# A wait split in two: the second token product waits for each tile of the first product's result on its own

## The chip, the cores and the metric

The kernel runs on one core of one Trainium2 chip. The metric is the device time of one execution in microseconds (us); of several executions the median is given. The engines are PE (TensorE, matmuls; PEld is its weight load), DVE (VectorE), ACT (ScalarE), POOL (GpSimd) and SP (SyncE, which here only issues DMAs).

## The reference

Four batches go through a gated linear recurrence ("attention"), a token and channel mixer, and a gated feed-forward layer. The part around the change is the token mixing of the second one. The shapes are batch 4, sequence 768, model width 384, token width 256.

```python
def _moe_ref(x, w_tok1, w_tok2, w_ch1, w_ch2):
    xt = x.transpose(0, 2, 1)                       # batch, 384, 768
    h = np.maximum(xt @ w_tok1, 0.0) @ w_tok2       # 768 -> 256 -> 768
    u = x + h.transpose(0, 2, 1)
    h2 = np.maximum(u @ w_ch1, 0.0) @ w_ch2         # 384 -> 1536 -> 384
    return (u + h2).astype(np.float32)
```

## The kernel before

Every fp32 operand of a large product is split into a top and a low part (`_hl`, top and low; the trace writes `_h` and `_l`), and a product is made of three matmuls: top by top, top by low, low by top. `product` at line 507 issues them, so most matmuls of the trace stand at L507. All big matmuls have 384 columns.

For each batch `b` the function `tokens(b)` on PE does two things. First, the first token product: `TK` = 2 tiles j of 128 token-hidden rows, each of 18 matmuls into its own PSUM bank (3 and 4), and a signal `h1_ps` after each. ACT turns each bank into the top part `h1_hl[0]` (L825, signal `h1_hi`), DVE makes the low part `h1_hl[1]` from the bank and the top part (L1063, signal `h1_lo`). Both engines do tile 0, then tile 1. PE is still at work on the product's tile 1 when tile 0 is turned.

Second, the second token product: six output tiles i, each of 384 tokens by 128 channels, in the banks 0, 1, 2, 3, 4, 0. An output tile begins with three transposes of `x_full` (L600, 128 columns each), which put x into the bank. Then come the matmuls whose stationary operand is the top part of h1: two for j = 0 and two for j = 1 (moving operands `w_tok2` top and low). Then come those whose stationary operand is the low part: one for j = 0, one for j = 1. ACT and DVE turn the bank into the two parts of u (L832, L1071), and PE goes on with the channel products (`channels1`, `channels2`), between which the attention of the next batch is placed.

In the trace the operands of a row read "out<-moving,stationary", and both w_tok1 and w_tok2 are named `w_tok`, both h1 and h2 `h`. `bank<-w_tok_h,h_h` and `bank<-w_tok_l,h_h` are the matmuls with a top part of h1 as stationary operand; `bank<-w_tok_h,h_l` those with a low part.

The order on every engine is written out by hand in the code. A wait that stands ahead of a matmul is carried by its weight load. PE's four batches are written out; ACT, DVE, POOL and SP loop over the batches 1 and 2. In batch 0 ACT and DVE also split pieces of the channel weights between the tiles of this stage (L761, L1000).

Of the kernel before, what the change touches and what calls it, by code (L numbers as in the profile page):

```python
# [36 lines left out]
def build(nc, q, k, v, f_logit, q_t, k_t, f_t, v_rows, w_tok1, w_tok2, w_ch1, w_ch2, w_in, conv_w, w_out, out):  # L37
# [8 lines left out]
    TK = w_tok1.shape[1] // P  # L46
# [16 lines left out]
    with ctx:  # L63
# [141 lines left out]
        def wait(eng, s, n):  # L205

            if not isinstance(n, int) or n > 0:
                eng.wait_ge(s, n)
# [44 lines left out]
        def is_first(b):  # L253
            return isinstance(b, int) and b == 0
# [248 lines left out]
        def _(pe):  # L503
            def product(dst, stationary, moving, start, stop, parts_=PASSES, **kw):

                for n, (a, c) in enumerate(parts_):
                    mm = pe.matmul(dst, stationary(a), moving(c), start=start and n == 0,  # L507
                                   stop=stop and n == len(parts_) - 1, **kw)
                return mm
# [62 lines left out]
            def tokens(b):  # L572
                if not is_first(b):
                    wait(pe, x_ready, b + 1)
                wait(pe, h2_lo, NIT * b)
                pe.wait_ge(even_lo, 1)
                for j in range(TK):
                    if is_first(b) and j:
                        slot(0, "count", 0)
                    for c in range(NCH):  # L580
                        if is_first(b) and j == 0:
                            wait(pe, x_lo, c + 1)
                        mm = product(mix[TOK1_BANK[j]][:, 0:DM], lambda a: w_tok1_hl[a][:, c, j * P:(j + 1) * P],
                                     lambda a: x_hl[a][:, c, :], c == 0, c == NCH - 1)
                    mm.then_inc(h1_ps, 1)

                if is_first(b):
                    wait(pe, x_ready, 1)
                pe.wait_ge(odd_lo, 1)
                for i in range(NU):  # L590
                    half, d = divmod(i, KD)
                    dst = mix[TOK2_BANK[i]]
                    if i < KD:
                        wait(pe, z_part, NU * b)
                    if i in (3, 4):
                        wait(pe, h1_lo, TK * b + i - 2)
                    if i == 5:
                        wait(pe, u_lo, NU * b + 1)
                    for c in range(HCH):
                        pe.matmul(dst[:, c * P:(c + 1) * P], x_full[:, half * HCH + c, d * P:(d + 1) * P],  # L600
                                  ident[:, :], start=c == 0, stop=False, is_transpose=True, skip_group_check=True)
                    for parts, ready in ((TOPS_STATIONARY, h1_hi), (LOWS_STATIONARY, h1_lo)):
                        wait(pe, ready, TK * (b + 1))
                        for j in range(TK):
                            mm = product(dst[:, 0:HALF], lambda a: h1_hl[a][:, j, d * P:(d + 1) * P],
                                         lambda a: w_tok2_hl[a][:, j, half * HALF:(half + 1) * HALF],
                                         False, parts is LOWS_STATIONARY and j == TK - 1, parts, skip_group_check=True)
                    mm.then_inc(u_ps, 1)
# [38 lines left out]
            def mixed(b, nxt):  # L647
                tokens(b)
                for n in range(NIT):
                    channels1(b, n)  # L650
                    if nxt is not None:
                        for stage_ in SLOTS[n]:
                            slot(nxt, *stage_)
                    if n:
                        channels2(b, n - 1)
                channels2(b, NIT - 1)
# [563 lines left out]
```

## Time and profile before

| | |
|---|---|
| median of 3 runs | 679.65 us (679.3, 679.65, 681.35) |
| the profiled execution | 679.24 us, its span 677.4 us |
| mean granted TensorE clock | 0.998 |
| busy time of PE / DVE / ACT / POOL | 656.4 / 385.7 / 242.8 / 141.8 us |

The span runs from the first to the last instruction; 1.84 us lie around it. Engines are busy side by side, so busy times do not add up to the span. The matmuls' ends are modelled: a matmul of 384 columns has a duration of 0.33 us while the next one starts 0.17 us after it. What matters is the distance from start to start.

### The profile page before, as it was taken

The page shows a single profiled execution, that of the slowest core. Times are in us where ns is not written, and L with a number is a line of the kernel's source. Part 1 is how long each engine was busy: PE and PEld are TensorE (multiplying, and loading weights), DVE is VectorE, ACT ScalarE, POOL GpSimd, SP SyncE. Part 2 cuts the span into 40 slices and gives each one's busy share as a digit, 9 for nine tenths or more (in the row PEclk, how much of TensorE's full clock was granted, in tenths as well). Part 3 has the DMA queues.
Part 4 walks back from the last instruction along what each step waited for, and adds up shares of the span by engine and source line. Part 5 has one row for each costly group of instructions (what it writes and reads, how often), then busy time and mean ns, then how long its engine had stood idle before and what let it go on. Part 6 is the DMA issues. An engine that isn't in the chain of part 4 may idle for free.

```text
span 677.4 us, 13053 instructions
## 1 busy us (share of the span) xinstructions
PE 656.4 (97%) x5120; PEld 635.8 (94%) x5120; DVE 385.7 (57%) x545; ACT 242.8 (36%) x506; POOL 141.8 (21%) x131
## 2 busy tenths in 40 slices
PE   3999999999999999999999999999999999999995
PEld 2889999999999999999999999999999999999995
DVE  8868756414644733445562321312986876876874
ACT  3754433313234322323342221211443543443532
POOL 5631232401322232122251234070020000000000
PEclk9999999999999999999999999999999999999999
DMA  6774422105121210512110364030023203200101
GB/s 175 199 191 144 125 60 83 36 1 165 36 72 54 65 37 29 147 48 71 47 49 35 102 233 154 2 117 0 1 71 140 71 0 140 71 1 17 54 1 70
DMA packets 51787, 52.74 MB, mean 78 GB/s; under 512 B 4272, under 2 KB 46512, under 8 KB 51728
## 3 DMA queue, kind: packets, MB, share of 16 engines
q1 hardware_dynamic: 50816, 48.78, 23.5%
q0 software_dynamic: 912, 3.16, 1.6%
q8 instruction: 40, 0.66, 0.4%
q14 instruction: 19, 0.16, 0.1%
HBM read 37.76 MB, written 14.16 MB: 77 GB/s over the span
## 4 chain that ended last, share of the span: by engine, by line
PE 93%; DVE 3%; ACT 1%; issue 1%; DMA 1%; POOL 0%; DVEq 0%; SPq 0%; ACTq 0%; POOLq 0%
PE bank L507 81%; PE bank L527 4%; PE bank L557 3%; PE bank L564 2%; PE bank L546 2%; PE bank L536 1%; PE bank L600 1%; DMA f_raw<-in_f_t 1%; DVE conv_acc L1166 1%; DVE p_sb L946 0%; ACT h_h L825 0%; DVE g_sb L1144 0%; ACT g_h L924 0%; ACT gate L903 0%; POOL k_raw L451 0%
## 5 line engine op out<-in xcount | busy, mean ns | idle before, releaser
L1077 DVE SCALAR_TENSOR_TENSOR h_l<-bank,h_h 128x384 fp32r<-128x384 f32 x96 | 52.4, 550 | 166.6 <-ACT h_h L843 166.6
L843 ACT ACTIVATE h_h<-bank 128x384 fp32r<-128x384 f32 x96 | 47.2, 491 | 190.7 <-PE bank L507 190.7
L507 PE MATMUL bank<-h_h,w_ch_h 128*128 128x384 f32 x288 | 100.4, 349 | 0.0
L507 PE MATMUL bank<-h_h,w_ch_l 128*128 128x384 f32 x288 | 96.6, 335 | 0.0
L507 PE MATMUL bank<-u_h,w_ch_l 128*128 128x384 f32 x288 | 96.4, 335 | 0.0
L507 PE MATMUL bank<-u_h,w_ch_h 128*128 128x384 f32 x288 | 96.2, 334 | 0.0
L507 PE MATMUL bank<-u_l,w_ch_h 128*128 128x384 f32 x288 | 96.2, 334 | 0.0
L447 POOL TENSOR_TENSOR q_sc<-q_raw,p_sb 128x512 f32<-128x512 f32 x24 | 30.9, 1286 | 175.1 <-DVE p_sb L946 172.2
L1166 DVE SCALAR_TENSOR_TENSOR conv_acc<-h_sb,conv_sb,conv_acc 128x768 f32<-128x768 f32 x64 | 65.8, 1029 | 2.3
L507 PE MATMUL bank<-w_out_h,g_h 128*128 128x384 f32 x192 | 64.3, 335 | 1.6 <-ACT g_h L924 1.6
L507 PE MATMUL bank<-h_l,w_ch_h 128*128 128x384 f32 x288 | 65.4, 334 | 0.0
L507 PE MATMUL bank<-w_out_l,g_h 128*128 128x384 f32 x192 | 64.1, 334 | 0.0
L507 PE MATMUL bank<-z_h,w_in_l 128*128 128x384 f32 x192 | 64.1, 334 | 0.0
L507 PE MATMUL bank<-z_h,w_in_h 128*128 128x384 f32 x192 | 64.1, 334 | 0.0
L507 PE MATMUL bank<-z_l,w_in_h 128*128 128x384 f32 x192 | 64.1, 334 | 0.0
L507 PEld LDWEIGHTS bank<-h_h,w_ch_h 128*128 128x128 f32 x288 | 54.0, 188 | 2.4
L507 PEld LDWEIGHTS bank<-h_h,w_ch_l 128*128 128x128 f32 x288 | 54.2, 188 | 0.0
L507 PEld LDWEIGHTS bank<-u_h,w_ch_l 128*128 128x128 f32 x288 | 54.1, 188 | 0.0
L507 PEld LDWEIGHTS bank<-u_h,w_ch_h 128*128 128x128 f32 x288 | 54.1, 188 | 0.0
L507 PEld LDWEIGHTS bank<-u_l,w_ch_h 128*128 128x128 f32 x288 | 54.1, 188 | 0.0
L903 ACT ACTIVATE gate<-conv_acc 128x768 f32<-128x768 f32 x32 | 27.1, 848 | 72.3 <-DVE conv_acc L1166 72.3
L507 PEld LDWEIGHTS bank<-h_l,w_ch_h 128*128 128x128 f32 x288 | 51.2, 188 | 0.2
(109 smaller groups left out, 1183.3 us busy)
## 6 DMA issues: line engine op xcount, KB each, us to landing
f_raw<-in_f_t SPq DMA_DIRECT2D x48, 96.0 KB, 2.6
q_raw<-in_q_t SPq DMA_DIRECT2D x48, 96.0 KB, 2.5
k_raw<-in_k_t SPq DMA_DIRECT2D x48, 96.0 KB, 2.5
v_nat<-in_v_rows SPq DMA_DIRECT2D x24, 192.0 KB, 2.6
stage<-in_moe_w_ch SPq DMA_DIRECT2D x6, 768.0 KB, 5.2
z_scratch_h<-stage SPq DMA_DIRECT2D x24, 192.0 KB, 1.9
z_scratch_l<-z_out SPq DMA_DIRECT2D x24, 192.0 KB, 1.9
z_h<-z_scratch_h SPq DMA_DIRECT2D x4, 1152.0 KB, 6.2
```

Of the source, the lines that this page charges most:

```text
L447: pool.tensor_tensor(q_of(b, c)[:, :, :], q_raw[c % 2][:, :, :], p_of(b, c)[:, :, :], ALU.mult).then_inc(q_scaled, 1)
L507: mm = pe.matmul(dst, stationary(a), moving(c), start=start and n == 0, stop=stop and n == len(parts_) - 1, **kw)
L527: mm = pe.matmul(dst[:, p * P:(p + 1) * P], k[rows, p, :], q[rows, p, :], start=True, stop=True)
L536: mm = pe.transpose(at0[:, p * P:(p + 1) * P], k[:, p, :], ident[:, :])
L546: mm = pe.matmul(kv_bank(b)[rows, p * D:(p + 1) * D], k_row[:, p, rows], v_nat[c % 2][:, i * D:(i + 1) * D], start=True, stop=True)
L557: mm = pe.matmul(dst[rows, i * D:(i + 1) * D], scored[i % 2][:, i // 2, rows], v_nat[c % 2][:, i * D:(i + 1) * D], start=i == 0, stop=c == ...
L564: mm = pe.matmul(dst[rows, p * 2 * D:(p + 1) * 2 * D], q[:, p, rows], state_blocks[:, p, :], start=False, stop=True, skip_group_check=True)
L600: pe.matmul(dst[:, c * P:(c + 1) * P], x_full[:, half * HCH + c, d * P:(d + 1) * P], ident[:, :], start=c == 0, stop=False, is_transpose=T ...
L843: act.activation(h2_hl[0][n % 2][:, :], mix[3 + n % 2][:, 0:HALF], ACT.Relu).then_inc(h2_hi, 1)
L903: act.activation(gate[f % 2][:, :], conv_acc[f % 2][:, :], ACT.Sigmoid).then_inc(gates, 1)
L1077: dve.scalar_tensor_tensor(h2_hl[1][n % 2][:, :], mix[3 + n % 2][:, 0:HALF], 0.0, h2_hl[0][n % 2][:, :].bitcast(F32), ALU.max, ALU.subtrac ...
L1166: dve.scalar_tensor_tensor(acc[:, :], h[:, tap:tap + S], conv_sb[:, f, tap:tap + 1], acc[:, :], ALU.mult, ALU.add).then_inc(conv_step, 1)
```

## The change

`tokens(b)` waits, for every output tile, for both tiles of h1 (the value `TK * (b + 1)`) ahead of the group of matmuls with the top part, and once more ahead of the group with the low part. The changed kernel waits inside each group, for tile j alone (the value `TK * b + j + 1`) ahead of the matmuls of that j.

```diff
                     for parts, ready in ((TOPS_STATIONARY, h1_hi), (LOWS_STATIONARY, h1_lo)):
-                        wait(pe, ready, TK * (b + 1))
                         for j in range(TK):
+                            wait(pe, ready, TK * b + j + 1)
                             mm = product(dst[:, 0:HALF], lambda a: h1_hl[a][:, j, d * P:(d + 1) * P],
                                          lambda a: w_tok2_hl[a][:, j, half * HALF:(half + 1) * HALF],
                                          False, parts is LOWS_STATIONARY and j == TK - 1, parts, skip_group_check=True)
```

The instructions and their order stay the same on all engines. What differs is which of PE's instructions carry a wait. PE before, the first two output tiles of the first batch's second token product (three transposes, then four matmuls with the top part of h1 and two with the low part):

```order
L600 MATMUL bank<-ident,x_full 128x128 [waits odd_lo,x_ready]
L600 MATMUL bank<-ident,x_full 128x128 x2
L507 MATMUL bank<-w_tok_h,h_h 128x384 [waits h1_hi]
L507 MATMUL bank<-w_tok_l,h_h 128x384
L507 MATMUL bank<-w_tok_h,h_h 128x384
L507 MATMUL bank<-w_tok_l,h_h 128x384
L507 MATMUL bank<-w_tok_h,h_l 128x384 [waits h1_lo]
L507 MATMUL bank<-w_tok_h,h_l 128x384
L600 MATMUL bank<-ident,x_full 128x128 x3
```

The same place in the changed kernel:

```order
L600 MATMUL bank<-ident,x_full 128x128 [waits odd_lo,x_ready]
L600 MATMUL bank<-ident,x_full 128x128 x2
L507 MATMUL bank<-w_tok_h,h_h 128x384 [waits h1_hi]
L507 MATMUL bank<-w_tok_l,h_h 128x384
L507 MATMUL bank<-w_tok_h,h_h 128x384 [waits h1_hi]
L507 MATMUL bank<-w_tok_l,h_h 128x384
L507 MATMUL bank<-w_tok_h,h_l 128x384 [waits h1_lo] x2
L600 MATMUL bank<-ident,x_full 128x128 x3
```

The third matmul with a top part and the second with a low part now carry a wait of their own; the first of each group waits for tile 0 alone. The other tiles change in the same way: 24 output tiles, two more waits in each, and every matmul of these has at most one.

## Rows read from the trace of the kernel before

**Rows 1.** The page's first part: busy time, share of the span, instructions.

```profile
PE 656.4 (97%) x5120; PEld 635.8 (94%) x5120; DVE 385.7 (57%) x545; ACT 242.8 (36%) x506; POOL 141.8 (21%) x131
```

**Rows 2.** The chain that ended last, by engine, as shares of the span.

```profile
PE 93%; DVE 3%; ACT 1%; issue 1%; DMA 1%; POOL 0%; DVEq 0%; SPq 0%; ACTq 0%; POOLq 0%
```

**Rows 3.** Waits of PE and PEld from 38 us on: total us, times, longest.

```profile
PE bank L507 <- ACT g_h L924: 1.6, 1, 1.6
PE bank L507 <- ACT h_h L825: 1.1, 4, 0.3
...
PEld bank L507 <- ACT h_h L825: 2.0, 4, 0.6
```

**Rows 4.** The chain in order of time, two stretches: start, us, what.

```profile
45.03 0.50 ACT h_h L825
...
393.72 82.20 PE bank L507 x474
...
481.72 179.17 PE bank L507 x1032
```

**Rows 5.** Timeline of the fourth batch, end of tokens 1, tiles 1 and 2: start, us, engine.

```profile
385.71 0.49 PE L600 MATMUL bank<-ident,x_full 128*128 128x128 f32 x3
385.97 0.49 ACT L825 ACTIVATE h_h<-bank 128x384 fp32r<-128x384 f32 x1 [2.63 <-PE bank L507]
386.49 0.56 DVE L1063 SCALAR_TENSOR_TENSOR h_l<-bank,h_h 128x384 fp32r<-128x384 f32 x1 [2.56 <-ACT h_h L825]
386.51 0.19 PEld L507 LDWEIGHTS bank<-w_tok_h,h_h 128*128 128x128 f32 x1 [0.55 <-ACT h_h L825]
...
386.62 0.19 PEld L507 LDWEIGHTS bank<-w_tok_l,h_h 128*128 128x128 f32 x1
386.80 0.34 PE L507 MATMUL bank<-w_tok_l,h_h 128*128 128x384 f32 x1
...
387.67 0.49 PE L600 MATMUL bank<-ident,x_full 128*128 128x128 f32 x3
387.89 0.19 PEld L507 LDWEIGHTS bank<-w_tok_h,h_h 128*128 128x128 f32 x1
...
388.17 0.34 PE L507 MATMUL bank<-w_tok_l,h_h 128*128 128x384 f32 x1
...
388.52 0.34 PE L507 MATMUL bank<-w_tok_l,h_h 128*128 128x384 f32 x1
...
388.70 0.51 PE L507 MATMUL bank<-w_tok_h,h_l 128*128 128x384 f32 x2
```

**Rows 6.** Timeline of the first batch, the same place.

```profile
44.83 0.49 PE L600 MATMUL bank<-ident,x_full 128*128 128x128 f32 x3
...
45.57 0.19 PEld L507 LDWEIGHTS bank<-w_tok_h,h_h 128*128 128x128 f32 x1 [0.49 <-ACT h_h L825]
...
46.73 0.49 PE L600 MATMUL bank<-ident,x_full 128*128 128x128 f32 x3
```

**Rows 7.** Timeline: a weight load released by DVE, in the gated stage.

```profile
480.71 0.95 DVE L1150 TENSOR_TENSOR g_l<-g_sb,g_h 128x768 fp32r<-128x768 f32 x1
...
481.72 0.19 PEld L507 LDWEIGHTS bank<-w_out_h,g_l 128*128 128x128 f32 x1 [0.59 <-DVE g_l L1150]
```

**Rows 8.** Timeline: a weight load released by DVE shortly after its turn, second batch.

```profile
152.04 0.06 DVE L1058 MEMSET mark<- 128x1 f32 x1 [1.44 <-issue]
...
152.15 0.19 PEld L507 LDWEIGHTS bank<-x_h,w_tok_h 128*128 128x128 f32 x1 [0.17 <-DVE mark L1058]
...
152.26 0.19 PEld L507 LDWEIGHTS bank<-x_l,w_tok_h 128*128 128x128 f32 x1
```

**Rows 9.** The matmuls with low parts, all: ns min/median/max, first and last start.

```profile
L507 PE MATMUL bank<-w_tok_h,h_l x48: 334/338/343, 46.4 to 394.4; 128*128 128x384 f32 x48
```

**Rows 10.** Timeline of the first batch where the channel products begin.

```profile
51.88 1.01 DVE L1071 TENSOR_TENSOR u_l<-bank,u_h 128x384 fp32r<-128x384 f32 x2
...
53.51 0.19 PEld L507 LDWEIGHTS bank<-u_h,w_ch_h 128*128 128x128 f32 x1
```

## The prediction

> **What bounds the kernel now.** I read the page's totals first, then the chain, then PE's waits, then the timeline around the change. PE is busy for 97% of the span [rows 1] and holds 93% of the chain that ended last [rows 2]. The chain runs on PE without a break over long stretches: 474 matmuls in 82.20 us behind the fourth batch's token stage, 1032 in 179.17 us in the gated part [rows 4]. So a microsecond taken out of PE's program is a microsecond less at the end, unless PE then meets something late.
>
> From 38 us on PE waits in few places, and four of these waits are those that the change touches: PE's weight load waits for ACT's `h_h` of L825 for 2.0 us in total, once per batch [rows 3]. The same wait is in the chain, as ACT's 0.50 us at 45.03 [rows 4]. Rows 5 show one of them from near. In the fourth batch the three transposes of output tile 1 start at 385.71. In output tile 2, where nothing is late, the first load with a part of h1 starts 0.22 us behind the transposes (387.67 to 387.89). In tile 1 it would therefore start at 385.93, but starts at 386.51: ACT works on the second tile of h1 from 385.97 to 386.46, and the load follows 0.05 us later. PE stands still for 0.58 us there. In the first batch it is 45.57 less (44.83 + 0.22), or 0.52 us [rows 6]; the length of an output tile agrees, 1.90 us there (46.73 less 44.83) and 1.96 us in the fourth against 1.38 us for an undisturbed one (388.70 plus two distances of 0.175, less 387.67) [rows 5, 6].
>
> **What the change does to this.** While PE waits for tile 1 of h1, tile 0 has long been done in both parts; the two matmuls of the top part of j = 0 could run. The change lets them. Step by step in the fourth batch, from rows 5:
>
> 1. The loads of the two matmuls of j = 0 start at 385.93 and 0.11 us later, and the second matmul starts at 385.71 + 0.50 = 386.21. Both stand in the old gap. Two matmuls of 384 columns are two distances of 0.175 us (388.17 to 388.52), so 0.35 us of PE's work moves into the gap.
> 2. The first load of j = 1 still waits for ACT, which was released by the first product and not by anything that moves. It starts at 386.51, as the first load does now, and the second 0.11 us later (386.62), its matmul at 386.80. The part of the stall that is left is 386.51 less 386.21, 0.30 us.
> 3. The low part of j = 0 follows: its load at 386.80, its matmul at 386.97. It needs the low part of tile 0 only, ready long ago.
> 4. The load of the low part of j = 1 would start with that matmul, at 386.97. DVE makes this part from 386.49 to 387.05. From the end of a DVE instruction to a load that waits for it pass 0.05 us (152.04 + 0.06 to 152.15) [rows 8] or 0.06 us (480.71 + 0.95 to 481.72) [rows 7]. So the load starts at 387.10: here is a **new wait of 0.13 us**. Before, this load came 0.35 us later and found the part ready.
> 5. A load that was late is followed by the next one 0.11 us later and not 0.17, in both places where I see it (386.51 to 386.62 in rows 5, 152.15 to 152.26 in rows 8), since no matmul holds it up. The next load, of tile 2's first transpose, is then at 387.21 and the transpose at 387.39 in place of 387.67.
>
> The gain is 0.28 us: 0.35 moved into the gap, less 0.07 for the new wait (0.13 less the 0.06 that a late load wins back). In the other three batches ACT is done some 0.06 us sooner after the transposes, but DVE follows ACT by the same distance, and the steps from the release on are the same; so 0.28 in each. **The sum: 4 x 0.28 = 1.12 us.**
>
> The bounds. If the new wait costs nothing, the gain is 4 x 0.35 = 1.40. If the load behind a late one comes a full 0.17 later, all 0.13 is lost, and the gain is 4 x 0.22 = 0.88. I take the middle value, since two rows show the distance of 0.11.
>
> The Trainium skill, "TensorE: Matmul & The Clock Gate", section "Architectural detail: the array is 16× 32×32, not 1× 128×128", says that a matmul can begin before its weight load is complete. By this rule the load of 0.11 us behind the wait in step 4 would be hidden, and the sum would be 1.40 us. In both places of step 5 the trace has the next load 0.11 us behind the late one, so I keep 1.12.
>
> The 48 added waits (two in each of 24 output tiles) are carried by weight loads that are there already; in each order list above every such matmul has one wait at most. Eight of them are in the first output tiles, priced above. The other 40 find their tile ready. Their price is that of a satisfied wait: the first low-part matmul of a tile carries one today, and comes 0.18 us behind the matmul before (388.52 to 388.70) where matmuls without a wait come at 0.175. All 48 matmuls with low parts, half of them with a wait, last 334 to 343 ns [rows 9]; one behind a late load lasts 0.44. So I put nothing for it; at 0.005 us each it would be 0.2 us.
>
> **What is late next.** In the rest of a token stage the banks are free: the only wait with little room is in the first batch, where DVE also splits channel weights. `channels1` of the first tile waits for u's fourth low part, which ends at 51.88 + 1.01 = 52.89; its load is at 53.51 [rows 10] and comes to 53.23. Room of 0.34 us is left; a load there would be late only if the whole stage came forward by more than 0.6. The weight split itself lies beside PE's work. Between batches PE waits 0.17 us for DVE's mark [rows 8], which DVE sets after the last channel tile that PE itself gave it, so it comes forward with PE. The same holds for the two waits in the gated part (1.6 us for `g_h` at the end [rows 3] and the one in rows 7): what they wait for comes from PE's own products. So the gain goes through to the end.
>
> The profiled execution took 679.24 us; less 1.12 that is 678.12. The median of the runs is 679.65, 0.4 us above; less 1.12 it is 678.53. I take 678.3 between the two.
>
> **The rivals.**
>
> - *The new wait is free.* Gain 1.40 us, about 678.0. It speaks for it that only 0.13 us is missing; against it, rows 8, where the load behind one that is late by 0.17 comes 0.11 after it. Chance 0.10. The rule of the Trainium skill, "TensorE: Matmul & The Clock Gate", that is named above would give this case.
> - *Nothing is gained.* A late load stands behind another (steps 2 and 4), and if the restart of PE costs as much as the two matmuls bring, tile 2 starts where it did: 679.2 to 679.7. For this the new wait would have to cost 0.35 us per batch in place of 0.07, five times what rows 8 show. Chance 0.05.
> - *Slower: a wait stops a weight load from running ahead.* PE loads weights while the matmul before still runs. If a wait, even one that is satisfied, held the load back until that matmul has gone, each of the 40 satisfied new waits would cost the load's 0.11 us: 4.4 us, less 1.12, so 3.3 us slower, about 682.8. It is slower than before from 0.028 us per wait, and measurably from 0.08. Against it stand rows 9 and the 0.18 of rows 5. Chance 0.03.
> - *The whole stall goes.* Only if PE's loads of other tiles could pass the waiting one: 3 x 0.52 + 0.58 = 2.14 us, about 677.4. The order of the matmuls is unchanged, so I see no way to it. Chance 0.02.
>
> **How the numbers follow.** The forecast has 0.80. Its own bounds are 0.88 to 1.40 us of gain, which from 679.24 to 679.65 make 677.8 to 678.8. One of three runs of before lay 1.7 us above the median, so the median of a few runs can lie high by some tenths or, seldom, a microsecond. The range of 677.4 to 680.0 takes in the free wait and the case of no gain, and leaves out the slower rival. A change of less than 0.3% (2.04 us) can't be told from none in this kernel; the forecast is 0.16%. Faster by more than that: 0.08, for the last rival and scatter; slower: 0.04; within: 0.88.
>
> **What the changed kernel's profile would show.** The two matmuls of j = 0 start 0.2 us behind the transposes in all four first output tiles; the wait of PEld for ACT's L825 falls from 2.0 us to about 0.9 (three of 0.22 and one of 0.28, behind loads that end at 45.35 and 386.23); a new wait of PEld for DVE's L1063 appears four times with about 0.12 each; from the first transposes of output tile 1 to those of tile 2 it is 1.61 to 1.68 us in place of 1.90 to 1.96; all other output tiles stay at 1.38. The prediction is wrong if those tiles grow (the third rival), if the low part's load is late by more than 0.2, or if PE stands still somewhere in the first batch's channel products where it did not before.

## The result, and the profile after

The changed kernel took 678.88 us (median of 22 runs), the kernel before 681.08 us in the runs beside them: a ratio of 0.9977, 95% interval 0.9968 to 0.9986. That is a gain of 1.6 us, between 1.0 and 2.2. It is real, though below the 0.3% that the prediction held to be the least that can be told from none. The ratio is that of the means (680.81 and 679.23 us); the medians differ by 2.2 and the fastest executions (679.19 and 677.97) by 1.22. The forecast of 678.3 us lay 0.6 us under the median and in its range; against the 681.08 of these runs the same 1.12 us would have given 679.96.

The profiled execution of the changed kernel has a longer span than the one of before, 679.4 us against 677.4. The reason lies ahead of all that was changed. The first matmul of the first token product starts at 38.12 us in the profile of before and at 41.29 in this one. From there to the end of the span it is 639.28 us before (677.4 less 38.12) and 638.11 after: 1.17 us less. I use this distance below and call it **the stretch**. The view gives the span to 0.1 us, so every stretch is good to 0.05 us either way.

PE's waits in the changed kernel from 38 us on, of the weight loads (total us, times, longest):

```profile
PEld bank L507 <- ACT g_h L924: 2.3, 2, 1.9
...
PEld bank L507 <- ACT h_h L825: 0.9, 4, 0.3
```

The wait for ACT's L825 fell from 2.0 us [rows 3] to 0.9; the one at the end of the kernel stayed. The timeline of the changed kernel, first batch and then fourth, at the places of [rows 6] and [rows 5]:

```profile
47.98 0.49 PE L600 MATMUL bank<-ident,x_full 128*128 128x128 f32 x3
...
48.72 0.19 PEld L507 LDWEIGHTS bank<-w_tok_h,h_h 128*128 128x128 f32 x1 [0.22 <-ACT h_h L825]
...
49.60 0.49 PE L600 MATMUL bank<-ident,x_full 128*128 128x128 f32 x3
...
387.92 0.49 PE L600 MATMUL bank<-ident,x_full 128*128 128x128 f32 x3
388.14 0.19 PEld L507 LDWEIGHTS bank<-w_tok_h,h_h 128*128 128x128 f32 x1
...
388.25 0.19 PEld L507 LDWEIGHTS bank<-w_tok_l,h_h 128*128 128x128 f32 x1
388.42 0.33 PE L507 MATMUL bank<-w_tok_l,h_h 128*128 128x384 f32 x1
388.70 0.56 DVE L1063 SCALAR_TENSOR_TENSOR h_l<-bank,h_h 128x384 fp32r<-128x384 f32 x1 [2.56 <-ACT h_h L825]
388.72 0.19 PEld L507 LDWEIGHTS bank<-w_tok_h,h_h 128*128 128x128 f32 x1 [0.28 <-ACT h_h L825]
388.72 0.44 PE L507 MATMUL bank<-w_tok_h,h_h 128*128 128x384 f32 x1
...
389.00 0.49 PEld L507 LDWEIGHTS bank<-w_tok_h,h_l 128*128 128x128 f32 x2
389.18 0.58 PE L507 MATMUL bank<-w_tok_h,h_l 128*128 128x384 f32 x2
389.44 0.40 PEld L600 LDWEIGHTS bank<-ident,x_full 128*128 128x128 f32 x3
389.59 0.38 PE L600 MATMUL bank<-ident,x_full 128*128 128x128 f32 x2
```

In the fourth batch the first load for j = 0 starts 0.22 us behind the transposes, where before the first load came after 0.80. The first load of j = 1 waits for ACT, 0.28 us where the load of before waited 0.55 [rows 5]. The next tile's transposes come after 1.67 us (387.92 to 389.59); before it was 1.96. The new wait for DVE does not stand in the list of waits: the weight load idles only 0.11 us for it (389.19 to 389.30), and no view here lists an idle time under 0.15. The timeline puts the two low-part loads together in one row, and the wait shows in that row's length: 0.36 us in the trace of before (387.15 to 387.51) and 0.49 here, so the second load comes 0.13 later.

In the first batch the same tile is 1.62 us long (47.98 to 49.60). Before it was 1.90 [rows 6]. The gain in this tile is 0.28 us in each batch, 1.12 in all. Behind the first token matmul the list of PE's waits has no new entry, so nothing came late by 0.15 us or more in the first batch's channel products.

### The profile page after: what moved, and what is told of

The parts are those of the page before. It is cut to its first block, busy times and chain, and to the rows that moved or that the text cites. A ratio compares the mean times of both kernels' runs of the same rounds, so it can differ in the third digit from the quotient of the medians.

```text
span 679.4 us, 13053 instructions
## 1 busy us (share of the span) xinstructions
PE 659.9 (97%) x5120; PEld 638.5 (94%) x5120; DVE 385.6 (57%) x545; ACT 242.6 (36%) x506; POOL 141.8 (21%) x131
## 4 chain that ended last, share of the span: by engine, by line
PE 94%; DVE 2%; ACT 1%; issue 1%; SPq 1%; DMA 0%; DVEq 0%; ACTq 0%
PE bank L507 80%; PE bank L527 4%; PE bank L557 3%; PE bank L564 2%; PE bank L546 2%; PE bank L536 2%; PE bank L600 1%; SPq L288 1%; DVE conv_acc L1166 1%; DMA f_raw<-in_f_t 0%; DVE g_sb L1144 0%; ACT g_h L924 0%; ACT gate L903 0%; ACT x_full L754 0%; DVE p_sb L946 0%
```

## The experiments

The quantities are the length of output tile 1 (from its first transpose to that of output tile 2) in the first batch, and the stretch, the span less the start of the first token matmul. Where output tile 2's transposes are moved, the two tiles are taken together; they last 3.27 us before and 2.99 in the changed kernel. Each row is one profiled execution. The diffs of the first three edits are against the kernel before, the later ones against the changed kernel.

| kernel | first token matmul, us | span, us | stretch, us | tile 1, us |
|---|---|---|---|---|
| before | 38.12 | 677.4 | 639.28 | 1.90 |
| before again | 40.05 | 679.6 | 639.55 | 1.89 |
| the 48 waits alone | 41.23 | 680.6 | 639.37 | 1.89 |
| low part's wait alone | 38.53 | 677.9 | 639.37 | 1.89 |
| top part's wait alone | 38.35 | 677.2 | 638.85 | 1.79 |
| the change | 41.29 | 679.4 | 638.11 | 1.62 |
| the change again | 39.29 | 677.3 | 638.01 | 1.62 |
| order by j | 39.43 | 677.6 | 638.17 | 1.62 |
| transposes between | 40.04 | 678.1 | 638.06 | tiles 1 and 2: 2.95 |
| transposes first | 38.54 | 675.6 | 637.06 | tiles 1 and 2: 2.74 |
| transposes first, again | 42.53 | 679.5 | 636.97 | tiles 1 and 2: 2.74 |

**The kernel before, once more, unchanged.** No edit.

> The kernel before once more, unchanged, for the scatter of the first 40 us. Theory: the total differs from run to run by 1 to 3 us, and all of it lies ahead of the first matmul of the first token product (38.1 us in the first profile of before); from there to the last instruction it is 639.3 us within 0.1. Rival: the stretch behind it varies too, by half a microsecond or more.

The first token matmul starts 1.9 us later than in the first profile, the stretch is 0.27 us longer (0.2 to 0.3, as the spans are rounded). So the scatter of the total comes almost wholly from the first 40 us, and two stretches of one kernel can differ by 0.2 us or more, where I expected 0.1. Over all eleven profiles the first token matmul starts between 38.12 and 42.53 us; what makes it late is in the last section.

**The 48 waits alone.** The price of a wait that is satisfied.

```diff
-                        wait(pe, ready, TK * (b + 1))
                         for j in range(TK):
+                            wait(pe, ready, TK * (b + 1))
```

> The waits of the kernel before, for both tiles of h1, stand inside the loop over j: the same 48 additional waits as in the change, none of which can let anything start earlier. My theory (a satisfied wait on a weight load is free): output tile 1 lasts 1.89, 1.89, 1.89, 1.95 us in the four batches from its first transpose to the next tile's, the others 1.38 to 1.40, and from the first matmul of the first token product to the last instruction it is 639.3 us, as before. The rival (a wait keeps the weight load from running ahead, 0.11 us each): output tiles 2 to 6 last 1.6 us, and the stretch is 644 us or more.

Output tile 1, 2 and 3 of the first batch, in its timeline:

```profile
47.93 0.49 PE L600 MATMUL bank<-ident,x_full 128*128 128x128 f32 x3
...
49.82 0.49 PE L600 MATMUL bank<-ident,x_full 128*128 128x128 f32 x3
...
51.20 0.49 PE L600 MATMUL bank<-ident,x_full 128*128 128x128 f32 x3
```

1.89 and 1.38 us, as before. The stretch of 639.37 lies between the two of before. The rival of a load that can't run ahead is out: it asked for 1.6 us in place of 1.38.

**The low part's wait alone.**

```diff
-                        wait(pe, ready, TK * (b + 1))
                         for j in range(TK):
+                            wait(pe, ready, TK * b + j + 1 if parts is LOWS_STATIONARY else TK * (b + 1))
```

> Only the wait for the low part is per tile; the top group still waits for both tiles. Theory: nothing changes, since before the change both low tiles are ready when their loads come (0.10 us after DVE's end at the least): output tile 1 lasts 1.89 us (1.95 in the last batch), and the stretch from the first token matmul to the end is 639.3 us. Rival (each half of the edit brings its share): 1.75 us.

Nothing changed: tile 1 has 1.89 us, the stretch 639.37, inside the two of before.

**The top part's wait alone.**

```diff
-                        wait(pe, ready, TK * (b + 1))
                         for j in range(TK):
+                            wait(pe, ready, TK * b + j + 1 if parts is TOPS_STATIONARY else TK * (b + 1))
```

> Only the wait for the top part is per tile; the low group still waits for both tiles. Theory: PE does the two matmuls of j = 0 in the gap, but then the first low-part load waits for DVE's second tile, until 1.33 us after the first transpose, and both low matmuls come behind it: output tile 1 lasts 1.79 us (1.85 in the last batch), a gain of 0.1 per batch, 0.4 in all. Rival (the gain is that of the two matmuls moved, the low wait matters little): 1.55 to 1.62 us and 1.1 to 1.4 in all.

Its timeline, first batch:

```profile
45.05 0.49 PE L600 MATMUL bank<-ident,x_full 128*128 128x128 f32 x3
...
45.79 0.19 PEld L507 LDWEIGHTS bank<-w_tok_h,h_h 128*128 128x128 f32 x1 [0.22 <-ACT h_h L825]
...
46.38 0.30 PEld L507 LDWEIGHTS bank<-w_tok_h,h_l 128*128 128x128 f32 x2 [0.29 <-DVE h_l L1063]
46.38 0.62 PE L507 MATMUL bank<-w_tok_h,h_l 128*128 128x384 f32 x2
...
46.84 0.38 PE L600 MATMUL bank<-ident,x_full 128*128 128x128 f32 x2
```

The top part's loads go as in the full change, but then both low loads wait for DVE's second tile, at 46.38, or 1.33 us behind the transposes. Tile 1 has 1.79 us: a gain of 0.10 of the 0.28. The stretch is 638.85, 0.4 to 0.7 less than before. So the two halves of the edit are not additive: 0.10 alone, nothing alone, 0.28 together. The low part's wait per tile is worth 0.17 us (1.79 less 1.62), as much as one matmul, only when the top part's is per tile too.

**Order by j.** Three matmuls instead of two in front of the wait.

```diff
-                    for parts, ready in ((TOPS_STATIONARY, h1_hi), (LOWS_STATIONARY, h1_lo)):
-                        for j in range(TK):
+                    for j in range(TK):
+                        for parts, ready in ((TOPS_STATIONARY, h1_hi), (LOWS_STATIONARY, h1_lo)):
                             wait(pe, ready, TK * b + j + 1)
```

> The changed kernel, with the order inside an output tile by j: top, top, low of j = 0, then top, top, low of j = 1. So three matmuls in place of two can run while PE waits for the second tile of h1. Theory: the last load of output tile 1 still waits for DVE's second low part, 1.33 us after the first transpose, so the tile lasts 1.62 us (1.67 in the last batch), as in the changed kernel; nothing is gained or lost. Rival (the stall for the top part is what bounds the tile, and filling it with a third matmul takes 0.17 us off): 1.45 us, 0.7 in all.

Its timeline, first batch:

```profile
46.12 0.49 PE L600 MATMUL bank<-ident,x_full 128*128 128x128 f32 x3
...
46.80 0.34 PE L507 MATMUL bank<-w_tok_h,h_l 128*128 128x384 f32 x1
46.86 0.19 PEld L507 LDWEIGHTS bank<-w_tok_h,h_h 128*128 128x128 f32 x1
...
47.46 0.19 PEld L507 LDWEIGHTS bank<-w_tok_h,h_l 128*128 128x128 f32 x1 [0.29 <-DVE h_l L1063]
...
47.74 0.49 PE L600 MATMUL bank<-ident,x_full 128*128 128x128 f32 x3
```

The low matmul of j = 0 has gone into the first gap and fills almost all that was left of it, and the time came back as 0.29 us of waiting for DVE. Tile 1 has 1.62 us, as in the change. What bounds the tile after the change is DVE's second low part, and no longer the top part's gap.

**Transposes between.** Output tile 2's transposes stand between the top and the low group of output tile 1; the start of a tile (its waits and transposes) is moved into a function `head`.

```diff
+                head(0)
                 for i in range(NU):
...
+                    if i > 1:
+                        head(i)
                     for parts, ready in ((TOPS_STATIONARY, h1_hi), (LOWS_STATIONARY, h1_lo)):
+                        if i == 0 and parts is LOWS_STATIONARY:
+                            head(1)
                         for j in range(TK):
```

> The changed kernel, with output tile 2's three transposes (0.33 us of PE work into another bank) ahead of the low-part matmuls of output tile 1. Theory: they cover the wait for the second low part, but not that for the second top part; output tiles 1 and 2 together, which last 2.99 us in the changed kernel (3.06 in the last batch), last 2.93 (2.99), 0.06 to 0.07 less, 0.26 in all. Rival (the second wait was free): no difference.

From its timeline, first batch: tiles 1 and 2 together.

```profile
46.74 0.49 PE L600 MATMUL bank<-ident,x_full 128*128 128x128 f32 x3
...
47.48 0.19 PEld L507 LDWEIGHTS bank<-w_tok_h,h_h 128*128 128x128 f32 x1 [0.22 <-ACT h_h L834]
...
48.16 0.30 PEld L507 LDWEIGHTS bank<-w_tok_h,h_l 128*128 128x128 f32 x2
...
49.69 0.38 PE L600 MATMUL bank<-ident,x_full 128*128 128x128 f32 x2
```

The low loads stand together again (0.30 us for two), and the two tiles have 2.95 us. In the change they have 2.99 (1.62 and 1.38): 0.04 to 0.05 us less. In the second and third batch it is 0.06 (2.95 against 3.01) and in the fourth 0.06 (3.00 against 3.06), so 0.24 in all where I expected 0.26. In the second and third batch 0.02 of it lies in the changed kernel's output tile 2, which lasts 1.40 there and 1.38 in the first. So covering the new wait brings 0.04 to 0.06 us per batch. It costs something, and little. The stretch of 638.06 does not tell this from the change, since two runs of one kernel differ by more.

**Transposes first.** Both transposes ahead of everything that needs h1.

```diff
+                head(0)
                 for i in range(NU):
...
+                    if i == 0:
+                        head(1)
+                    elif i > 1:
+                        head(i)
                     for parts, ready in ((TOPS_STATIONARY, h1_hi), (LOWS_STATIONARY, h1_lo)):
```

> The changed kernel, with the transposes of output tiles 1 and 2 both ahead of the first matmul with a part of h1. Theory: 0.33 us more of PE work lies in front of both waits; the load for the second top tile would come at 0.83 us after the first transpose and the release at 0.74 (0.80 in the last batch), the last low load at 1.36 against 1.33 (1.39). No wait is left or 0.03 us; output tiles 1 and 2 together last 2.76 us in place of 2.99, 0.9 to 1.0 us less in all than the changed kernel and 2.1 less than before: from the first token matmul to the last instruction 637.1 us, ratio to before 0.9969. Rival (PE is held by something else, such as the bank's release): the stretch stays at 638 and the ratio at 0.998.

Its timeline, first batch:

```profile
45.23 0.82 PE L600 MATMUL bank<-ident,x_full 128*128 128x128 f32 x6
45.43 0.49 ACT L834 ACTIVATE h_h<-bank 128x384 fp32r<-128x384 f32 x1 [0.54 <-PE bank L507]
45.77 0.19 PEld L507 LDWEIGHTS bank<-w_tok_h,h_h 128*128 128x128 f32 x1
...
45.95 0.56 DVE L1072 SCALAR_TENSOR_TENSOR h_l<-bank,h_h 128x384 fp32r<-128x384 f32 x1 [0.47 <-ACT h_h L834]
...
46.41 0.36 PEld L507 LDWEIGHTS bank<-w_tok_h,h_l 128*128 128x128 f32 x2
...
47.97 0.49 PE L600 MATMUL bank<-ident,x_full 128*128 128x128 f32 x3
```

The list of PE's waits has no entry left for ACT's or DVE's part of h1, and the two tiles last 2.74 us. The stretch is 637.06, 1.0 less than in the change. Its ratio to before is 0.9958, interval 0.9942 to 0.9974; that of the changed kernel, run beside it, 0.9979 (0.9963 to 0.9995). These two intervals overlap, so what tells the versions apart is the stretch and the length of the two tiles, and not the timed runs. The medians are 677.55 us (11 executions) and 679.12 (12), where before had 681.44.

The old waits with both transposes first were not run. An estimate from the rows: the first load with a part of h1 would stand 0.54 us behind the first transpose (45.23 to 45.77), and ACT's second tile releases it 0.74 behind (45.43 + 0.49 + 0.05), so 0.20 is lost of an undisturbed 2.74, and the two tiles last 2.94. That is 0.33 less than the 3.27 of before, where the split alone brought 0.28. So it is not shown that the split is the better of the two edits where only one is made.

**The change once more**, beside it:

> The changed kernel once more, timed on the same chip as the version with the transposes first. Theory: from the first token matmul to the last instruction 638.1 us, ratio to before 0.998. If the version with the transposes first is what it should be, its ratio is 0.0014 lower.

The stretch was 638.01, the ratio 0.9979.

One of the 12 executions of the version with the transposes first took 1657.93 us; it is in no ratio and no median here. I ran the version again for that reason.

> The version with both transposes first once more, because one of its 12 executions took 1657.93 us and the others 677.1 to 680.2. If that one was something of the chip's or the host's, no such execution comes again; ratio to before 0.996 to 0.997, and from the first token matmul to the last instruction 637.0 us. If it belongs to this order of the work (the branch into the slow recurrence for a batch), it comes again in about one of twelve, near 1658 us.

Eight executions took 676.95 to 681.34 us (ratio 0.9954, interval 0.9936 to 0.9973), the stretch was 636.97, and none was long. What the long one was is open: there is no profile of it, so nothing shows whether a batch was redone in the branch for the recurrence or the chip was held up. The other 19 executions of this version, 34 of the changed kernel and 23 of the kernel before beside it did not show it. Whoever uses this version should first know it.

## Why the prediction was right

**The gap was the two matmuls' worth, and the release did not move.** Step 1 and 2 of the prediction had the first load of j = 1 at 0.80 us behind the transposes in the fourth batch; it is at 0.80 (387.92 to 388.72). In the gap stand the two matmuls of j = 0. The wait that is left was said to be 0.28 as PE's weight load sees it, and is 0.28; the total of four was said to be 0.9 us, and is 0.9.

**The new wait.** Steps 4 and 5 had it at 0.13 us and its price at 0.07. The wait is 0.13, the tile is 0.28 us shorter, as forecast, and the version with the top part's wait alone and the one by j show DVE's second low part as the bound. What covering it with the transposes brought was 0.04 to 0.06. Step 5 was right in its sum and not in its parts: the load behind the late one comes 0.14 us after it in the fourth batch and not 0.11, and its transpose 0.15 after that and not 0.18. That the two misses of 0.03 cancel is luck. The Trainium skill ("TensorE: Matmul & The Clock Gate", "Architectural detail: the array is 16× 32×32, not 1× 128×128") states that a matmul can begin before its weight load is complete. The starts in the rows agree with that: the late load and its matmul both start at 388.72. What the prediction drew from it, a wait that is hidden and a tile of 1.55 us (1.90 less 0.35), did not come: the tile has 1.62. The mark I gave for the new wait was wrong: it stands in no row of the list of waits, but in the length of a row of two loads. Who looks for it in the list alone takes it for absent.

**The waits themselves cost nothing.** The run with 48 waits of the old value shows it directly; the prediction had argued it from the waits that were there.

**The gain went through to the end.** Four times 0.28 is 1.12 us. The stretches differ by 1.17 between the first two profiles, and by 1.36 between the means of two each (639.42 and 638.06), with a scatter of up to 0.27 in one kernel. The timed ratio gives 1.6 us, and its interval, 1.0 to 2.2, takes in both. A part of the rest is seen: the other output tiles became a little shorter too. All 24 output tiles together last 35.46 us before and 34.19 in the changed kernel, 1.27 less: 1.12 in the four first tiles and 0.15 in the others (0.05 in each of the first three batches, 0.01 in the fourth). From the chains of the first batch, tiles 2 to 5 begin at 46.89 and end at 52.45 before, 5.56 us. In the changed kernel, chain in order of time:

```profile
49.76 0.33 PE bank L600 x3
...
55.27 0.33 PE bank L600 x3
```

That is 5.51 us, 0.05 less. I did not expect it, the prediction had these tiles at an unchanged 1.38, and I do not know the cause; it can't be the added waits by themselves, since the version with all of them at the old values has 5.57 us there.

**What the prediction did not see** was the scatter. Its base was 679.42 us (678.3 + 1.12), from three runs with a median of 679.65; over 22 runs the median was 681.08, 1.66 us above that base and more than the whole gain. The two medians differ by 2.20 us, 1.08 more than forecast, which brought the result back to 0.6 above the forecast. That these two nearly cancel is luck, and the total is no proof of the mechanism; the tile lengths and the stretch are. From the profiles the scatter is that of the first 40 us, where nothing of the change lies.

## What to carry to other kernels

A wait for the last of several pieces, placed ahead of work on the first, costs what could have run in between; splitting it was free here, where the 48 waits rode on weight loads that were there anyway. The gain ends at the next late piece: ask, for every wait that is split, when the piece behind it is ready (here DVE's low part, 1.33 us behind the transposes), and split both (here the top part's wait alone gained 0.10 of the 0.28). Independent work moved ahead of the first dependent piece brought another 1.0 us on top of the split's 1.2: the next tile's start in another bank is a cover for such a gap. And where runs scatter by more than a change is worth, compare a stretch that begins behind the source of the scatter.

## What the runs showed of the hardware that was not expected

- The first 40 us vary by 4.4 us from execution to execution (the first token matmul at 38.12 to 42.53 us), while the 637 to 640 us that follow repeat within 0.3 for one kernel. A good part of this is the pace of TensorE there. The same 16 small matmuls of L527, in the timeline of the kernel before:

```profile
19.31 1.16 PE L527 MATMUL bank<-q_sc,k_raw 48*128 48x128 f32 x16
```

In that of the changed kernel:

```profile
19.73 2.08 PE L527 MATMUL bank<-q_sc,k_raw 48*128 48x128 f32 x16
...
26.82 1.27 PE L527 MATMUL bank<-q_sc,k_raw 48*128 48x128 f32 x16
```

In that of the run with 42.53:

```profile
30.09 2.08 PE L527 MATMUL bank<-q_sc,k_raw 48*128 48x128 f32 x16
```

The last row lies in a stretch with a granted clock of 0.50, which is 1.2 GHz of the two levels 1.2 and 2.4. At 19.73 the changed kernel is as slow, although the clock column gives 1.00 there: the trace has no record of the clock before its first one, at 18.74 us in the profile of before and at 27.52 in this one, with PE busy from 13.94 on in both. In seven of the eleven profiles the first record, at full clock, comes at 18.2 to 19.9 us. In the other four (before again, the 48 waits, the change, transposes between) it comes at 24.2 to 27.5, and their first token matmul starts at 40.04 to 41.29. Both kernels have early and late ones, so it does not belong to the change. Two of the seven early ones start at 39.29 and 39.43; in the first of these PE waits 0.8 us for the DMA that brings `v_nat`, and in the second a DMA of `v_nat` is 6.15 us of the chain.
- In the run with 42.53 the clock also fell. PE had stood still for 1.3 us until 26.06, waiting for the DMA of `v_nat`, and for 0.95 us until 28.61, waiting for ACT; from 28.58 to 35.41 the granted clock was 0.50, and then full again, with PE busy from 28.61 on. The windows view of that run, 30 to 40 us, has the mean over both levels, 0.73 (busy time and instructions of PE, PEld, DVE, ACT, POOL, then the clock, the DMA share and GB/s):

```profile
30.00:40.00 10.00, 10.00 (x183) 9.12 (x182) 5.61 (x14) 6.06 (x15) 4.47 (x4) 0.73 0.22 64
```

- The load behind one that is late comes 0.11 us after it when PE had been standing still (386.51 to 386.62). This is no mark of a late load: behind the transposes of the changed kernel two loads that wait for nothing are 0.11 apart too (388.14 to 388.25). It is 0.13 to 0.14 in the changed kernel, where the late load came while a matmul was running: the second low-part load starts at 389.30 (389.00 + 0.49 - 0.19), the next at 389.44. The matmul of that next load then follows after 0.15 and not after 0.18, so the sum of 0.28 was met all the same.
- Output tiles with the same instructions last 1.37 to 1.40 us. In the kernel before, with the 48 waits alone and with the low part's wait alone, one sequence of these lengths stands in every batch. In the changed kernel the first batch, the next two and the fourth have a sequence each, and the fourth's differs between the two profiles of this kernel. The cause is open; it is worth 0.05 us in each of the first three batches here.
